# Value tiles of 96 rows in one transfer, block means kept in SBUF, and the first stretch of an attention and experts kernel reordered

## The diff under test

- A value tile now has 16 instead of 15 rows on either side of its 64, so its 96 rows are one overlapping read of memory: one transfer per head in place of three. Only the first and the last head need two. The zeroing of tile edges shrinks to one small memset; counts are written once for all four slots, and pairs go round four slots.
- Block sums are made in four chunks of 96 rows (four heads) in place of three of 128, stay in SBUF, and are copied to the value tiles from there.
- Keys and queries of pairs 0 to 2 are loaded with `(p j)` in place of `(j p)`: each partition reads six rows in one run. VectorE (`regroup_k`) and ScalarE (`regroup_q`) copy them into the layout that the transposes read, and the evictions of the transposes write with a stride of six so that the columns are in order.
- SyncE's order of loads at the start is changed; the transposes of pair 1 are split around the first `turn_probs`; in `scores` all window matmuls come before the wait for the key maxima.

```diff
-            load_qk(0)
-            sp.dma_start(emb_sb[:, :], emb).then_inc(emb_loaded, 16)
-            sp.dma_start(v_blk[:, 0, :], v_blocks[:, 0, :]).then_inc(vb_loaded[0], 16)
+            load_raw(0)
+            load_blocks(0)
+            load_raw(1)
+            load_windows(0)
+            load_raw(2)
             sp.dma_start(tau_sb[:, 0:1], tau.broadcast_to([P, 1])).then_inc(tau_loaded, 16)
-            sp.wait_ge(zeros_made, 1)
-            load_near(0, 0, free=True)
-            load_qk(1)
...
+            load_means(0, subs=SUBS)
+            load_windows(1)
+            load_means(1, subs=SUBS)
+            load_blocks(1)
+            load_turned(3)
+            load_windows(2)
+            load_turned(4)
+            load_windows(3)
+            load_blocks(2)
+            load_means(2)
+            load_means(3)
...
+            def load_raw(pair):
+
+                par = pair % 2
+                for dst, src, loaded, copied in ((k_raw, k_rows, k_loaded, k_regrouped),
+                                                 (q_raw, q_rows, q_loaded, q_regrouped)):
+                    if pair >= 2:
+                        sp.wait_ge(copied, pair - 1)
+                    sp.dma_start(dst[par][:, :, :, :].rearrange("p h j d -> p h (j d)"),
+                                 src[:, 2 * pair:2 * pair + 2, :]).then_inc(loaded[par], 16)
...
+            def regroup_k(pair):
+
+                par = pair % 2
+                dve.wait_ge(k_loaded[par], 16 * (pair // 2 + 1))
+                if pair >= 2:
+                    dve.wait_ge(qk_filled, 3 * (pair - 2) + 2)
+                dve.tensor_copy(k_side[par][:, :, :, :].rearrange("p j h d -> p h j d"), k_raw[par][:, :, :, :])\
+                   .then_inc(k_regrouped, 1)
...
+                        sp.dma_start(dst[0:NEAR, :, hh, 0:D], v_windows(head, 0, NEAR, 0, SUBS))\
+                          .then_inc(v_loaded[slot], 16)
...
-            for c in (1, 2):
+            def sum_chunk(c):
                 pool.wait_ge(vb_loaded[c], 16)
+                end_waits()
...
-                after(pool.tensor_tensor(v_mean[:, c, :], v_blk[:, c, 0:D], v_blk[:, c, D:2 * D], ALU.add))
-                pool.dma_start(mean_dram[c * P:(c + 1) * P, :], v_mean[:, c, :]).then_inc(means_stored[c], 16)
-
+                pool.tensor_tensor(v_mean[:, c, :], v_blk[:, c, 0:D], v_blk[:, c, D:2 * D], ALU.add)\
+                    .then_inc(means_made, 1)
...
+            for pair in range(2, PAIRS):
+                if pair in (3, 5):
+                    sum_chunk((pair + 1) // 2)
...
+            regroup_k(0)
             embeddings()
             move_kq(0, 0, first=True, bank=4)
...
             row_max(0, 0, 0)
+            regroup_k(1)
             sum_blocks()
             row_max(0, 0, 1)
-            move_kq(0, 1, first=True)
+            add_halves()
+            move_kq(0, 1, first=True, bank=6)
             key_max(0, 1)
-            pair_step(0, 0, True, between=invert_tau)
+            pair_step(0, 0, True, between=lambda: (regroup_k(2), invert_tau()))
```

More of the change, by code:

```diff
@@ L23 @@
 SUBS = S // QS
-NEAR = QS + 2 * (WIN - 1)
-SUM0 = 96
+PAD = WIN
+NEAR = QS + 2 * PAD
+SUM0 = NEAR
 COLS = SUM0 + NSUM
-PAD = WIN - 1
 TILES = S // P
@@ L31 @@
 CH = P
+RAW = 3
+VSLOTS = 4
+VCH = 4
+VROWS = B * H * NSUM // VCH
 NEG = -float(1 << 30)
@@ L61 @@
 WARM = 14
-def v_slot(it, par):
-    return par + 2 * (isinstance(it, int) and it == PAIRS // 2 - 1)
 def build(nc, q, k, v, emb, tau, w1, w2, w_in, w_out, out):
@@ L80, in build @@
         y_dram = nc.dram_tensor("y_rows", [N + HB * P, DM], F32).ap()
-        mean_dram = nc.dram_tensor("mean_rows", [B * H * NSUM, D], F32).ap()
         ident = sb("ident", [P, P])
@@ L104, in build @@
         first = ExitStack()
-        v_blk = sb("v_blk", [P, 3, BLOCK * D], scope=first)
+        v_blk = sb("v_blk", [VROWS, VCH, BLOCK * D], scope=first)
         first.close()
         w_raw = sb("w_raw", [P, 2 * PIECES, PIECE])
+        early = ExitStack()
+        k_raw = [sb(f"k_raw{i}", [P, 2, TILES, D], scope=early) for i in range(2)]
+        q_raw = [sb(f"q_raw{i}", [P, 2, TILES, D], scope=early) for i in range(2)]
+        early.close()
         x_rows = sb("x_rows_sb", [P, 2, DM])
@@ L118, in build @@
         v_win = [sb(f"v_win{i}", [COLS, SUBS, 2, VW], scope=one) for i in range(4)]
-        k_t = [sb(f"k_t{i}", [P, PAD + S + SUM0 - QS], scope=one) for i in range(2)]
+        k_t = [sb(f"k_t{i}", [P, PAD + S + PAD], scope=one) for i in range(2)]
         q_t = [sb(f"q_t{i}", [P, S], scope=one) for i in range(2)]
@@ L129, in build @@
         x_all = sb("x_all", [P, PAIRS, TILES, CH], scope=one)
-        v_mean = sb("v_mean", [P, 3, D], scope=one)
+        v_mean = sb("v_mean", [VROWS, VCH, D], scope=one)
         emb_sb = sb("emb_sb", [E, DM], scope=one)
@@ L159, in build @@
         slot_id = sb("slot_id", [P, HB], scope=one)
-        sb("filler", [P, (96256 - 95000) // 4], scope=one)
+        sb("filler", [P, (96256 - 95000) // 4 + 30 - 64], scope=one)
         hots = ExitStack()
@@ L241, in build @@
         key_zeros_made = sem("key_zeros_made")
-        zeros_made = sem("zeros_made")
-        late_zeros_made = sem("late_zeros_made")
+        edge_made = sem("edge_made")
+        counts_made = sem("counts_made")
         band_made = sem("band_made")
@@ L251, in build @@
         v_loaded = [sem(f"v_loaded{i}") for i in range(4)]
-        vb_loaded = [sem(f"vb_loaded{i}") for i in range(3)]
-        mean_made = sem("mean_made")
+        vb_loaded = [sem(f"vb_loaded{i}") for i in range(VCH)]
+        means_made = sem("means_made")
+        k_regrouped = sem("k_regrouped")
+        q_regrouped = sem("q_regrouped")
         means_loaded = [sem(f"means_loaded{i}") for i in range(4)]
         means_spread = sem("means_spread")
-        means_stored = [sem(f"means_stored{i}") for i in range(3)]
         emb_loaded = sem("emb_loaded")
@@ L336, in build, with v_windows @@
         out_stored = sem("out_stored")
[L338 to L342, removed]
+        q_rows = q.rearrange("b h (p j) d -> p (b h) (j d)", p=P)
+        k_rows = k.rearrange("b h (p j) d -> p (b h) (j d)", p=P)
+        q_tiles = q.rearrange("b h (j p) d -> p (b h) j d", p=P)
+        k_tiles = k.rearrange("b h (j p) d -> p (b h) j d", p=P)
+        v_blocks = v.rearrange("b h (n t) d -> (b h n) (t d)", t=BLOCK).rearrange("(c p) x -> p c x", p=VROWS)
+        def v_windows(head, row, rows, sub0, subs):
+            return bass.AP(v.tensor, v.offset + (head * S + sub0 * QS + row - PAD) * D,
+                           [[D, rows], [QS * D, subs], [1, D]])
         w1_view = w1.rearrange("e (k p) (c f) -> e c p k f", p=P, c=PIECES)
@@ L357, in _ @@
         def _(sp):
-            def load_qk(pair):
+            def load_raw(pair):
                 par = pair % 2
-                for dst, src, loaded, turned in ((k_side, k_heads, k_loaded, 2), (q_side, q_heads, q_loaded, 3)):
+                for dst, src, loaded, copied in ((k_raw, k_rows, k_loaded, k_regrouped),
+                                                 (q_raw, q_rows, q_loaded, q_regrouped)):
                     if pair >= 2:
-                        sp.wait_ge(qk_filled, 3 * (pair - 2) + turned)
+                        sp.wait_ge(copied, pair - 1)
+                    sp.dma_start(dst[par][:, :, :, :].rearrange("p h j d -> p h (j d)"),
+                                 src[:, 2 * pair:2 * pair + 2, :]).then_inc(loaded[par], 16)
@@ L363, in load_qk, with load_turned, load_windows @@
+            def load_turned(pair):
+                par = pair % 2
+                for dst, src, loaded, turned in ((k_side, k_tiles, k_loaded, 2), (q_side, q_tiles, q_loaded, 3)):
+                    sp.wait_ge(qk_filled, 3 * (pair - 2) + turned)
                     for hh in range(2):
                         sp.dma_start(dst[par][:, :, hh, :], src[:, 2 * pair + hh, :, :]).then_inc(loaded[par], 16)
[L366 to L370, removed]
+            def load_windows(pair):
+                slot = pair % VSLOTS
+                if pair >= VSLOTS:
+                    sp.wait_ge(pv_done, 2 * (pair - VSLOTS) + 2)
@@ L371, in load_near @@
                 dst = v_win[slot]
                 for hh in range(2):
[L373 to L386, removed]
-                for hh in range(2):
-                    mean = mean_heads[:, bass.ds(4 * it + 2 * par + hh, 1), :]
-                    sp.dma_start(v_win[slot][SUM0:COLS, :, hh, 0:D], mean.broadcast_to([NSUM, SUBS, D]))\
-                      .then_inc(v_loaded[slot], 16)
@@ L392, in _ @@
-            load_qk(0)
-            sp.dma_start(emb_sb[:, :], emb).then_inc(emb_loaded, 16)
-            sp.dma_start(v_blk[:, 0, :], v_blocks[:, 0, :]).then_inc(vb_loaded[0], 16)
-            sp.dma_start(tau_sb[:, 0:1], tau.broadcast_to([P, 1])).then_inc(tau_loaded, 16)
-            sp.wait_ge(zeros_made, 1)
-            load_near(0, 0, free=True)
-            load_qk(1)
[L399 to L418, removed]
```

(160 more changed lines are left out.)

## The computation

```python
# stage 1: attention, q, k, v of 2 x 8 heads x 768 rows x 64
k_sum = k.reshape(B, H, 24, 32, D).max(axis=3)      # block maxima of keys
v_sum = v.reshape(B, H, 24, 32, D).mean(axis=3)     # block means of values
scores_l = where(abs(i - j) < 16, scale * q @ k.T, -1e9)
scores_s = scale * q @ k_sum.T + log(32)
a = softmax(concat([scores_l, scores_s]))
x = a @ concat([v, v_sum])                          # 1536 rows x 512
# stage 2: x rows routed by argmax to one of 8 experts
x = gate * (relu(x[mask] @ w1[e]) @ w2[e])          # 512 -> 1024 -> 512
# stage 3: dense, 512 -> 2048 -> 512
h = relu(x @ w_in);  out = (h * h) @ w_out
```

## Baseline

| | |
|---|---|
| time before | 543.25 us (541.85 to 545.23) |
| profiled execution | 544.5 us, span 542.7 us |
| TensorE busy | 515.9 us, 95% of the span |
| VectorE / ScalarE / GpSimd busy | 263.0 / 221.5 / 89.2 us |
| DMA packets | 83394, of them 47345 under 512 B; 69.53 MB |
| chain that ended last | PE 85%, DMA 5%, SyncE's queue 4%, VectorE 3% |

### Profiler output for the unedited kernel

One profiled execution on the slowest core, in us unless ns is written; L12 is line 12 of the kernel. 1 busy time (PEld: TensorE's weight loads), 2 busy tenths in 40 slices (PEclk: granted clock), 3 DMA queues, 4 the chain that ended last, 5 costly groups with the idle time before them and its releaser, 6 DMA issues.

```text
span 542.7 us, 9586 instructions
## 1 busy us (share of the span) xinstructions
PE 515.9 (95%) x3866; PEld 443.4 (82%) x3866; DVE 263.0 (48%) x434; ACT 221.5 (41%) x405; POOL 89.2 (16%) x123
## 2 busy tenths in 40 slices
PE   6579988799999999999999999999999999999997
PEld 5467877698999989899888888888888888888885
DVE  5547768677656867556762222234232333222222
ACT  3336656545675765436651212133222233222221
POOL 3673121202563121352010000000000000000000
PEclk8579999899999999999999999999999999999999
DMA  7996879795959858697410000040000012000002
GB/s 180 208 204 147 182 155 289 260 358 164 329 167 369 278 180 301 194 335 240 165 63 0 1 0 1 2 153 0 1 0 1 2 39 79 0 1 0 1 0 77
DMA packets 83394, 69.53 MB, mean 128 GB/s; under 512 B 47345, under 2 KB 67825, under 8 KB 82969
## 3 DMA queue, kind: packets, MB, share of 16 engines
q1 hardware_dynamic: 79896, 57.36, 35.8%
q0 software_dynamic: 3456, 11.60, 6.2%
HBM read 58.88 MB, written 10.06 MB: 127 GB/s over the span
## 4 chain that ended last, share of the span: by engine, by line
PE 85%; DMA 5%; SPq 4%; DVE 3%; issue 1%; POOL 1%; ACT 1%; DVEq 0%; POOLq 0%
PE psum L929 26%; PE psum L931 25%; PE psum L930 25%; SPq L375 2%; PE psum L777 1%; PE psum L923 1%; DMA mean_rows<-v_mean 1%; DMA x_rows_sb<-x_rows,gather_tab 1%; PE psum L715 1%; DMA v_blk<-in_v 1%; PE psum L1033 1%; PE psum L757 1%; POOL v_blk L578 1%; DMA k_side<-in_k 1%; PE psum L842 1%
## 5 line engine op out<-in xcount | busy, mean ns | idle before, releaser
L1746 DVE TENSOR_TENSOR h_sq<-h_relu 128x512 f32<-128x512 f32 x48 | 33.2, 691 | 140.2 <-ACT h_relu L1313 140.2
L1313 ACT ACTIVATE h_relu<-psum 128x512 f32<-128x512 f32 x48 | 28.7, 598 | 145.8 <-PE psum L931 145.8
L929 PE MATMUL psum<-wb_hi,h_hi 128*128 128x512 f32 x208 | 82.5, 397 | 0.1
L931 PE MATMUL psum<-wb_hi,h_lo 128*128 128x512 f32 x208 | 81.1, 390 | 0.0
L930 PE MATMUL psum<-wb_lo,h_hi 128*128 128x512 f32 x208 | 81.0, 389 | 0.0
L929 PE MATMUL psum<-x_hi,win_hi 128*128 128x512 f32 x192 | 74.9, 390 | 0.0
L930 PE MATMUL psum<-x_lo,win_hi 128*128 128x512 f32 x192 | 74.7, 389 | 0.0
L931 PE MATMUL psum<-x_hi,win_lo 128*128 128x512 f32 x192 | 74.7, 389 | 0.0
L929 PE MATMUL psum<-x_hi,wa_hi 128*128 128x256 f32 x224 | 63.8, 285 | 0.0
L931 PE MATMUL psum<-x_hi,wa_lo 128*128 128x256 f32 x224 | 63.4, 283 | 0.0
L930 PE MATMUL psum<-x_lo,wa_hi 128*128 128x256 f32 x224 | 63.4, 283 | 0.0
(11 more groups left out here) (209 smaller groups left out, 849.0 us busy)
## 6 DMA issues: line engine op xcount, KB each, us to landing
w_raw<-in_moe_w SPq DMA_DIRECT2D x56, 512.0 KB, 5.9
win_raw<-in_moe_w_in POOLq DMA_DIRECT2D x8, 512.0 KB, 7.1
w_raw<-in_moe_w_out SPq DMA_DIRECT2D x8, 512.0 KB, 4.0
k_side<-in_k SPq DMA_DIRECT2D x16, 192.0 KB, 3.2
q_side<-in_q SPq DMA_DIRECT2D x16, 192.0 KB, 4.7
v_blk<-in_v SPq DMA_DIRECT2D x3, 1024.0 KB, 6.9
v_win<-in_v SPq DMA_DIRECT2D x16, 192.0 KB, 3.1
x_rows<-x_all SPq DMA_DIRECT2D x8, 384.0 KB, 5.6
```

The source lines that it names most:

```text
L929: pe.matmul(o, l_hi, r_hi, start=start, stop=False)
L931: return pe.matmul(o, l_lo, r_hi, start=False, stop=stop)
L1313: act.activation(h_relu[f % 2][:, :], ps_h2[:, f % 2, :], ACT.Relu).then_inc(relu_made, 1)
L1746: dve.tensor_tensor(h_sq[f % 2][:, :], h_relu[f % 2][:, :], h_relu[f % 2][:, :], ALU.mult)\
```

## Measured

The edit hardly moved the run time (+0.45%).

The changed kernel took 545.36 us (543.04 to 547.71, 20 runs) beside 543.64 us of the kernel before in the same session. The ratio is 1.0045, 95% interval 1.0032 to 1.0058: slower by about 2.4 us (0.0045 x 543.64; the two medians differ by 1.7), where 7 us less was forecast. The profiled execution of the changed kernel took 547.18 us, 1.8 above its median, and that of the kernel before 544.5, 0.9 above, so the traces show the difference somewhat too large.

What follows compares the result with a forecast made beforehand. TensorE was taken as busy nearly without a gap from about 140 us, with room in the first 40 us: 10.4 us of room less 3.5 of costs, or 7 us off 543.25, gave 536.3 us (range 530.5 to 541.5).

Steps and rivals of the forecast that it cites:

- The waits for keys and queries of pairs 1 and 2: TensorE between 14.8 and 30.3 us: waits of 2.97, 1.22 and 4.16 us, 8.4 us together, should mostly go.
- Without the stop of 4.16 us the clock gives back about 2 us: TensorE's last early wait for keys and queries, before 30.3 us: without it, less low-clock work saves an estimated 2 us.
- The regrouping copies cost 1.1 us each: Three 128x768 copies each on VectorE and ScalarE: about 1.1 us each; those after the first cost perhaps 1 us together.
- the first scores come about 1 us later: Attention start: the first regrouping copy delays the first scores by about 1 us, net of the faster load.
- The means of pair 0 come 1.5 us late: Near 20 us: pair 0's means wait for VectorE behind two row maxima, costing the first values another 1.5 us.
- Later pairs run at the old pace: After the attention start: the later pairs keep their old pace, so the 7 us gain stays.
- The strongest way to the other side: GpSimd block sums come late for pairs 2 and 3, stopping TensorE some 4 us each; 545 us; no separate chance given.
- within 1%: Whole-kernel outcome class: time within 1% of the kernel before, chance 0.34; faster by over 1% had 0.6, slower 0.06.

## Looking back

### Why the prediction was wrong

The prediction was 536.3 us (530.5 to 541.5); the kernel took 545.4.

**The main cause.** The change did gain time, 9.6 us by the time TensorE had reached the values of pair 2, the third of eight pairs of heads. It then lost it in one new wait of 7.86 us, with the low clock behind it. The block sums of pair 2 were ready at 35.2 us, but their 6 KB copies into the value tile stood in SyncE's program behind two value tiles and a 768 KB load of the next blocks. They were issued at 39.28, landed at 46.12 behind these, and GpSimd's spread of them over the tile ended at 47.47, 0.1 us before TensorE went on. With the copy of pair 2 alone issued ahead of those loads, the spread ended 6.1 us earlier and the wait was 0.38 us. With the spread of pair 3 also put ahead of GpSimd's next sum the kernel took 542.75 us, a ratio to the kernel before of 0.9978 (0.9948 to 1.0007), clear of the changed kernel's 1.0045: the order of these copies and spreads accounts for the loss against the kernel before. In the kernel before the spread ended at 46.8 and was used at 49.28, so as late a landing cost nothing there.

**Behind it lies a second limit, shown in part.** With the loads and spreads reordered so that no wait was left at the values of pairs 2 and 3, the kernel took 543.1 us: 2 to 3 us back, not 9. The attention moves about 14 MB, nearly all in packets under 512 B, and the DMA engines were full in most of 20 to 60 us (share 1.00 to 1.11 at 217 to 243 GB/s; 0.74 from 30 to 40 us). With 1.6 MB of query loads left out the reordered kernel took 539.3 us and the changed one 542.5, a ratio lower by 0.0058 and 0.0045. The kernel before, whose DMA share is 0.80 from 40 to 60 us, gained nothing from the same cut (ratio 1.0001). So part of the lead was spent on the load of the DMA engines. How is not shown for the largest piece: in the trace of the reordered kernel the lead fell from 11.2 us at pair 2 to 7.1 at pair 3 at a stop of 2.73 us inside a row of matmuls, which the profile puts down to no transfer. With the 1.6 MB left out this stop was 1.03 us, and the lead still fell from 11.4 us to 5.5.

Step by step:

- *The waits for keys and queries of pairs 1 and 2, 8.4 us in all, mostly go.* Right in effect: the transposes of pair 2 begin at 21.76 us in place of 30.28. Part came back in another form, as 2.39 and 0.55 us of waiting for the regrouping copies of pair 1 and 1.23 us before its scores, which began 0.1 us after the strided ScalarE eviction of its queries had ended (19.74).
- *Without the stop of 4.16 us the clock gives back about 2 us.* It gave back 0.4. The work from the first transposes of pair 2 to the second values of pair 0 took 6.5 us (21.76 to 28.23) against 6.9 (30.28 to 37.16), as the waits just named kept the granted clock at 0.68 from 20 to 30 us. The new stop then cost clock of its own: from the first values of pair 2 to its second half the changed kernel took 7.3 us (47.58 to 54.88), the kernel before 4.8 us (49.28 to 54.11), so 2.5 us beside the 7.86.
- *The regrouping copies cost 1.1 us each, and the first scores come about 1 us later.* They took 556 ns on VectorE and 837 on ScalarE. The first scores began 2.4 us earlier, at 8.59 us against 11.03, and took 2.1 us in place of 3.8 (a higher clock and a new order of matmuls, not told apart). So 4.1 us of the lead came from a place where 1 us of loss was forecast. What was left out is the evictions that write with a stride of six: 1088 ns in place of 598 for 128x512 on ScalarE, 610 in place of 415 for 128x256 on VectorE.
- *The means of pair 0 come 1.5 us late.* They did not: the values of pair 0 began at 22.80 us without a wait.
- *Later pairs run at the old pace.* This is the step that failed. It took TensorE's pace from 40 us on, measured where the transfers came early enough, as a property of that stretch, and priced the waits of the later pairs at nothing. The runs showed a wait of 7.86 us at pair 2 in its place, as the inputs of pair 2 did not come sooner by the 9 us that TensorE did.
- *The strongest way to the other side: sums on GpSimd come late for pairs 2 and 3 and stop TensorE for some 4 us each, 545 us.* One of the two places (the spread of pair 2) was right, and at pair 3 no wait came. The mechanism was not right: GpSimd summed a chunk in 5.4 us, as before (5.3), and was done 12 us before TensorE went on. The delay was the order of the loads and the full DMA engines. That 545 us was also measured is partly luck, since one stop of 7.86 us came in place of two of 4. The outcome, slower by 0.45%, lies in the class "within 1%", which had a chance of 0.34.

How the 2.4 us build up in the traces: the changed kernel is 0.8 us behind at the second values of pair 2, 1.3 us when the first expert's rows are transposed (102.22 against 100.88), and 2.5 us behind at the end of the profiled span (545.2 against 542.7). The last 1.2 us came between 104 and 113 us, behind the wait for the first expert's rows; the clock was granted at 0.76 against 0.88 from 98 to 112 us. Whether that share of the difference belongs to every execution was not tested.

### What to carry to other kernels

When a change lets an engine arrive earlier, list for each later step when its inputs land and what stands ahead of them in the issuing queue. Here a transfer with 2.5 us of slack became the next wait once the consumer led by 9 us. Put small transfers that are soon needed ahead of large ones that are not, and look at the DMA share of the stretch before pricing a lead: here it was 0.80 from 40 to 60 us, and of a lead of 11 us some 3 were left at the end. To learn which of two limits holds, change one at a time and both together, as here with the order of the loads and the 1.6 MB of queries.

### What the runs showed of the hardware

- A full set of DMA engines moved very different amounts. With a share of 1.07 they moved 225 GB/s (changed kernel, 30 to 40 us, 8528 of 8539 packets under 512 B), with 1.08 they moved 371 GB/s (110 to 120 us, weights). The Trainium skill, "DMA: Bandwidth & Descriptors", section "Specifications", asks for transfers of at least 512 B for the full rate; the two windows agree.
- Copies of 6 KB took 6.8 us from issue to landing (39.28 to 46.12) behind a load of 768 KB and two of 288 KB, and 4.5 us (35.52 to 40.05) without them right ahead.
- A destination stride of 24 bytes made a ScalarE eviction of 128x512 1.82 times as long (1088 against 598 ns). The Trainium skill, "SBUF — State Buffer", section "Door 1: The DMA port swizzle", says that accesses crossing into a new 16-byte line pay a penalty; the trace agrees, for an eviction whose source in PSUM was contiguous in both kernels.
- TensorE stopped inside a row of 24 like matmuls, after 18 of them and with no input left to wait for. The stop came after the same matmul of the program in three kernels: 2.73 us in the reordered kernel (DMA share 1.00 from 40 to 50 us), 1.03 us there with fewer bytes (0.99), and 0.53 us with the copies of pair 2 alone put ahead (1.04). The share alone so does not set its length. The profile gives no releaser. Its cause stays open, and nothing was tried on it.
